# Extra drains of GpSimd's queue among the expert units, and two unused products behind the last sums of x

### What does this kernel compute?

```python
# retention, for each t
state = gamma * state + k[t] (outer) v[t];  y[t] = scale * q[t] @ state
# soft mixture
logits = x @ phi
d = softmax(logits, axis=0);  slot_input = d.T @ x
h = relu(slot_input[e] @ w1[e]);  slot_out[e] = h @ w2[e]
x = softmax(logits, axis=1) @ slot_out
# top-1 mixture
logits = normed(x) @ normed(expert_emb).T / tau
expert_idx = argmax(logits);  gate_w = softmax(logits)[expert_idx]
h = relu(x[mask] @ w1[e]);  out[mask] = gate_w * (h @ w2[e])
```

### What was edited?

In GpSimd's program a `drain` follows the windows 3, 6 and 9 (the fourth, seventh and tenth unit). In TensorE's program two products of 192 columns, whose results nobody reads, follow the last `sum_x`; they write into the bank of `psA`, which the first layer of the soft mixture begins anew afterwards.

```diff
+DRAINS = (3, 6, TF - 3)
...
             for i in range(TF):
                 window(i)
+                if i in DRAINS:
+                    pool.drain()
             extra(TF)
...
             sum_x(NT // GROUP - 1)
+            for _ in range(2):
+                mm(psA[:, 0:192], ident, cst[:, 0:192], start=True, stop=True)
             pe.wait_ge(seln_ready, 1)
             pe.wait_ge(group_added, NT // GROUP)
             for j in range(KD):
```

### What did one profiled run look like?

How to read it: one execution, slowest core, us unless ns; L and a number is a source line. 1 busy time by engine, 2 the same in 40 slices (tenths; PEclk the granted TensorE clock), 3 DMA queues, 4 the chain that set the end, 5 groups by cost and what they waited for, 6 DMA issues and landing times.

```text
span 363.1 us, 8951 instructions
## 1 busy us (share of the span) xinstructions
PE 328.6 (90%) x3536; PEld 247.5 (68%) x3537; DVE 138.6 (38%) x257; ACT 136.4 (38%) x243; POOL 105.4 (29%) x111
## 2 busy tenths in 40 slices
PE   6799999989999998999844999999999999999990
PEld 4688778777787775343232477888888888888870
DVE  2664355544545524704049982220122012211200
ACT  6345435354364443012011834443244324432310
POOL 4222121221212210001110456454545454543221
PEclk9999999999999999999975999999999999999996
DMA  8999999999999999999668402111211121111010
GB/s 209 247 280 263 266 299 287 300 233 300 294 298 300 252 323 375 382 386 386 222 171 315 171 24 75 45 58 45 74 43 58 43 72 43 58 46 60 31 63 32
DMA packets 82030, 67.46 MB, mean 186 GB/s; under 512 B 52712, under 2 KB 65208, under 8 KB 81984
## 3 DMA queue, kind: packets, MB, share of 16 engines
q1 hardware_dynamic: 77872, 57.27, 53.9%
q0 software_dynamic: 4096, 9.53, 7.9%
q10 hardware_dynamic: 16, 0.02, 0.0%
HBM read 58.93 MB, written 7.88 MB: 184 GB/s over the span
## 4 chain that ended last, share of the span: by engine, by line
PE 64%; SPq 15%; DMA 12%; DVE 3%; issue 2%; POOL 1%; ACT 1%; POOLq 0%; DVEq 0%; ACTq 0%
PE ps L1464 33%; SPq L308 7%; DMA W<-in_k_dram 5%; PE psAB L1311 4%; SPq L296 3%; PE psAB L1455 3%; DMA W<-in_moe_w_dram 3%; PE ps L1545 3%; PE psAB L1248 3%; PE psAB L1222 3%; DMA w_raw<-in_moe_w_dram 2%; PE ps L1240 2%; DMA W<-in_q_dram 2%; SPq L358 2%; PE psAB L1255 2%
## 5 line engine op out<-in xcount | busy, mean ns | idle before, releaser
L1042 DVE SCALAR_TENSOR_TENSOR h_low<-psAB,h_high 128x1024 fp32r<-128x1024 f32 x24 | 28.3, 1219 | 98.0 <-ACT h_high L577 97.9
L666 POOL TENSOR_TENSOR W<-W,cst 128x512 f32<-128x512 f32 x24 | 25.7, 1070 | 100.7 <-DMA W<-in_k_dram 81.3
L589 ACT ACTIVATE yout<-ps,gates 128x512 f32<-128x512 f32 x24 | 16.6, 690 | 88.0 <-PE ps L1464 86.7
L1464 PE MATMUL ps<-w_high,h_high 128*128 x176 | 44.6, 396 | 0.0
L1464 PE MATMUL ps<-w_low,h_high 128*128 x176 | 43.6, 390 | 0.0
L1464 PE MATMUL ps<-w_high,h_low 128*128 x176 | 43.5, 389 | 0.0
L700 POOL DMA_INDIRECT out_dram<-yout,target x24 | 24.3, 1011 | 62.3 <-ACT yout L589 61.7
L822 DVE TENSOR_TENSOR W<-psAB,cst 128x1024 f32<-128x1024 f32 x24 | 29.4, 1223 | 26.2 <-PE psAB L1222 26.2
L1464 PEld LDWEIGHTS ps<-w_low,h_high 128*128 128x128 f32 x176 | 33.0, 188 | 7.1 <-issue 0.2
L1464 PEld LDWEIGHTS ps<-w_high,h_low 128*128 128x128 f32 x176 | 33.0, 188 | 6.9
L1464 PEld LDWEIGHTS ps<-w_high,h_high 128*128 128x128 f32 x176 | 32.2, 188 | 6.5 <-issue 0.3
(11 more groups left out here) (238 smaller groups left out, 450.1 us busy)
## 6 DMA issues: line engine op xcount, KB each, us to landing
W<-in_moe_w_dram SPq DMA_DIRECT2D x36, 512.0 KB, 6.7
W<-in_moe_w_dram SPq DMA_DIRECT2D x10, 1024.0 KB, 11.6
W<-in_q_dram SPq DMA_DIRECT2D x12, 512.0 KB, 6.3
W<-in_k_dram SPq DMA_DIRECT2D x24, 256.0 KB, 5.9
W<-in_v_dram SPq DMA_DIRECT2D x24, 256.0 KB, 6.7
W<-in_moe_w_dram SPq DMA_DIRECT2D x3, 2048.0 KB, 10.6
w_raw<-in_moe_w_dram SPq DMA_DIRECT2D x4, 512.0 KB, 9.1
token_rows<-rows POOLq DMA_DIRECT2D x4, 384.0 KB, 4.7
```

Of the source, the lines that this page charges most:

```text
L666: nc.gpsimd.tensor_tensor(ks[n % 2].rearrange("p (h d) -> p h d", h=H), k_raw[n % 3].rearrange("p (h d) -> p h d", h=H), fac, ALU.mult).th ...
L1042: V.scalar_tensor_tensor(h_low[u][:, part_of], psAB[:, part_of], 0.0, h_high[u][:, part_of].bitcast(fp32), ALU.max, ALU.subtract).then_inc ...
L1464: return mm(z, of_tile(h, v)[:, j, :], w[:, ds(at + j * DM, DM)], **flags)
```

### How long did it take before?

| | |
|---|---|
| time, median of 3 | 365.42 us (365.24 to 368.42) |
| the profiled execution | 365.16 us, its span 363.1 us |
| TensorE matmuls busy | 328.6 us (90%) |
| VectorE busy | 138.6 us (38%) |
| ScalarE busy | 136.4 us (38%) |
| GpSimd busy | 105.4 us (29%) |
| retention | 0 to about 145 us |
| soft mixture and plan | about 145 to 208 us |
| units of the top-1 mixture | about 208 to 356 us |

### Faster or slower?

Run time went down by 0.92%.

| | before | after |
|---|---|---|
| median of 22 runs each | 366.74 us (362.34 to 371.40) | 362.74 us (360.00 to 365.83) |
| ratio after to before | | 0.9908, 95% interval 0.9887 to 0.9928 |
| profiled execution, its span | 365.16 us, 363.1 us | 360.83 us, 358.9 us |
| last scatter starts at | 355.14 us | 354.46 us |
| from there to the end of the span | 7.96 us | 4.44 us |

The kernel became faster by 0.92%, about 3.4 us. The ratio and its interval compare the faster executions alone; the medians in the table are of all 22 each and lie 4.0 us apart. In the two traces 3.52 us of the 4.2 us between the spans lie behind the last scatter's start (7.96 against 4.44 us).

The account below looks back on a forecast made before the run. TensorE was taken to bound the kernel, with GpSimd off its chain in the second mixture's windows. From 365.4 us, minus 2.5 for the closing drain and 0 for the rest gave 362.9 us, range 361.2 to 366.0.

Parts of the forecast that it names:

- The closing drain, minus 2.5 us: Kernel end: most of SyncE's 3.5 us barrier wait is GpSimd's closing drain; 2 to 3 us go, estimate minus 2.5.
- the prediction's own rule: Kernel end: the closing drain's length follows the number of GpSimd's transfers, with only six indirect ones left; marked as inference.
- The new drains cost nothing on the path: Behind the fourth and tenth windows: drains of 2 to 4 us mostly fit GpSimd's idle 3.28 and 3.14 us; cost 0.
- The unused products, 0: After the last sum_x: two products take about 0.65 us, fit TensorE's 0.96 us gap, gain no clock; cost 0.
- The strongest way to the other side: Each drain holds the queue 10 us or more, TensorE waits 1.5 us three times: about 369 us; slower 0.05.
- within 1%: Whole kernel: the outcome class of a time within 1% of before, chance 0.77; faster by over 1% had 0.18.

### Why was the prediction right?

**Where the time went.** The kernel ends when every engine has reached the closing barrier. Before the change SyncE, which waits for the last scatter's landing, waited there another 3.5 us (the closing wait); after it, 0.2 us. That is 3.3 us of the 3.4 us (0.92%, interval 0.72 to 1.13%) by which the kernel became faster. The three drains of GpSimd's queue alone, without the products, gave all of it: 362.78 us, ratio 0.9892 (0.9830 to 0.9953), with the same wait of 0.2 us. So what kept everybody waiting is work that GpSimd does when its queue is drained, at the latest at its end (its closing drain), and a drain in the middle of the kernel takes it away from there. The closing drain has no row of its own; it is read from this effect. Before the change 82 transfers of GpSimd stood ahead of it, after it six. How its length goes with their number:

| transfers since the last drain | closing wait | last scatter's start to the end |
|---|---|---|
| 6 (one drain behind the tenth unit) | 0.2 us | 4.6 us |
| 6 (the kernel after) | 0.2 us | 4.4 us |
| 6 (the three drains without the products) | 0.2 us | 4.4 us |
| 40 (one drain behind the fourth unit) | 1.0 us | 5.5 us |
| 82 (the kernel before) | 3.5 us | 8.0 us |
| 82 (the products without a drain) | 3.9 us | 8.0 us |
| 112 (before, with 30 transfers of one element added long ahead) | 6.5 us | 10.5 us |
| 112 (before, with 30 transfers of 128 elements added long ahead) | 3.2 us | 7.6 us |

Each row is one trace. The closing wait also moves with the landing of the last scatter (3.1 to 3.6 us), which the last column doesn't hold against it. By that column a transfer is worth 0.06 us from 40 to 82 (2.5 / 42) and 0.08 us from 82 to 112 (2.5 / 30); in the middle of the kernel a drain held GpSimd 4.36 us with 42 transfers and 7.13 us with 76, 0.08 us each. The last row doesn't fit: thirty transfers of 128 elements added nothing. So that the drains take the wait off the end is shown; that the number of transfers sets its length fits every trace but one, and why that one differs is open.

**The closing drain, minus 2.5 us.** The prediction took most of SyncE's wait of 3.5 us for GpSimd's closing drain, because the queue that the row names (TensorE's) had long been done; TensorE's last product ended at 353.6 us, the span at 363.1. The mechanism was read rightly. The size was short by 0.8 us: 2 to 3 us of the 3.5 were to go and 3.3 went. By the prediction's own rule, a length that follows the number of transfers, six of 82 would leave 0.3 us and 3.2 would go; it held some of the wait back without naming a reason. What the measured waits add is that part of the closing drain is hidden. If it begins when the last scatter has been issued, whatever fits under that scatter's landing (3.4 us in the kernel after) costs nothing, and with six transfers all of it fits. This would also be why 40 transfers wait 1.0 us and not half of 3.5. No row shows when the closing drain begins.

**The new drains cost nothing on the path.** Right, but not for the length that was assumed. The prediction sized a drain by the landing of the transfers that are still out, 2 to 4 us. The drain behind the fourth unit took 4.36 us, more than that and than the gap of 3.28 us, and with 76 transfers one took 7.13 us: its length goes with the transfers since the last drain, not with those still out. Behind the fourth unit the scatter came 1.1 us late, and the slack took that up; the other two drains fit their gaps. With a single drain behind the tenth unit, 7.13 us in place of a gap of 3.14, the scatter came 4 us late and TensorE's chain held: 362.86 us, ratio 0.9886 (0.9809 to 0.9963). So 4 us of slack are there, in the part of the kernel where no row loads are left; row loads that come 4 us late were not tried. From the first hidden layer on staged weights to the last scatter's start it is 136.44 to 136.47 us in the kernels before, after, and with this long drain.

**The unused products, 0.** Right as far as it can be seen. They were estimated at 0.65 us and took 0.92; the gap of 0.96 us in which they lie is 0.96 us with them too. Alone they gave 365.08 us, ratio 0.9966 (0.9928 to 1.0004); the drains alone gave 0.9892 (0.9830 to 0.9953), as much as both. TensorE's granted clock around them was 1.00 without them already. A gain under 0.7% is not excluded by the times, and no row shows one.

**The strongest way to the other side**, drains of 10 us or more that starve TensorE three times, didn't come: the longest drain of the three held the queue 4.36 us, and the longest in any run 7.13 us.

**How near the number came** is in part luck. The forecast of 362.9 us stands beside 362.74 measured, but it began at 365.4 us, the median of three executions, where the median of 22 is 366.74, and it took off 2.5 us where about 3.4 went. The two misses, 1.3 and 0.9 us, have opposite signs in the sum and largely cancel. The gain of 0.92% also lies close to the edge of "within 1%", and its interval (0.72 to 1.13%) reaches over it.

The trace's row for the last scatter is 1.00 us long and its landing comes 3.1 to 3.6 us after its start, so the end of GpSimd's work is not in its busy rows. The Trainium skill, "DMA: Bandwidth & Descriptors", section "SWDGE vs HWDGE vs iDMA", says that GpSimd's transfers are built in software, which appends their descriptors to rings. The trace agrees in so far as each indirect transfer keeps GpSimd itself busy for 0.94 to 1.02 us in most rows; no row shows the rings. What a drain costs, and how it grows, is from these runs alone.

### What carries over to other kernels?

Subtract the last visible instruction from the span: where several microseconds stand behind it (8.0 us here), look for a wait at the closing barrier and count the transfers that GpSimd has issued. A drain in a place where GpSimd is idle anyway moves that cost off the end. Here one did as much as three: behind the tenth of twelve units, with 76 of 82 transfers ahead of it and slack for the 7.13 us that it took (about 0.08 us for each transfer more). Fewer transfers on GpSimd's queue should shorten the end as well; no run had fewer, and thirty small ones more made it 2.5 us longer.

### What did the runs show that was not expected?

A finished transfer still costs at the end: thirty transfers of 4 bytes each, landed more than 200 us before, lengthened the stretch from the last scatter's start to the end from 8.0 to 10.5 us. Thirty of 128 elements each didn't (7.6 us), which is not explained.

Thirty transfers of the same 4-byte value to 128 partitions (15 KB in all) held up the weight stream, and the kernel took 397.09 us, some 30 us more. These transfers landed 18.1 us after their issue in the median and 30.3 us at most, against 5.0 us in the median for the ones of one element. Stretches of the two kernels (us, busy of the engines with counts, granted clock, DMA share, GB/s), first the one with thirty transfers of 128 elements:

```profile
150.00:175.00 25.00, 21.12 (x182) 8.25 (x178) 10.03 (x24) 2.22 (x3) 0.00 (x0) 0.89 0.19 58
```

then the kernel before:

```profile
150.00:175.00 25.00, 24.32 (x222) 8.73 (x218) 7.39 (x15) 4.69 (x7) 1.47 (x1) 1.00 1.05 386
```

From 150 to 175 us the DMA engines moved 58 GB/s where they moved 386 before, and TensorE then waited 17.3 us for weights in the second layer of the soft mixture, where the kernel before waited 0.5 us:

```profile
PE ps L1332 <- DMA W<-in_moe_w_dram: 17.3, 6, 6.5
```

Why so few bytes hold the stream up was not tried.
